# Attention and two expert layers on one core: one starting chunk of eight products in place of two, and another place for the token rows

**Profile.** The page is one execution under the profiler, slowest core; times in us unless marked ns, Lnnn a source line. Parts: engine busy times, 40 slices in busy tenths (PEclk is TensorE's granted clock), DMA queues, the critical chain, the costliest instruction groups (busy, mean ns, idle before and its releaser), DMA issues.

```text
span 654.0 us, 9473 instructions
## 1 busy us (share of the span) xinstructions
PE 629.4 (96%) x3678; PEld 563.1 (86%) x3678; DVE 396.2 (61%) x709; ACT 366.6 (56%) x558; POOL 89.2 (14%) x105
## 2 busy tenths in 40 slices
PE   6999999999999999999999999967999999999998
PEld 5888999999999999999999999955778788888886
DVE  0787844754864558457655655567865865676461
ACT  1687644444654444466545454536866667666662
POOL 0000431221121113111111212140000000000000
PEclk9999999999999999999999999997999999999999
DMA  8960132111121121114112111012000000000001
GB/s 332 419 258 27 64 124 70 65 65 65 38 92 65 66 65 65 64 66 161 66 64 66 65 67 40 24 43 87 2 16 34 17 33 32 17 18 32 32 18 48
DMA packets 14524, 48.91 MB, mean 75 GB/s; under 512 B 1808, under 2 KB 1936, under 8 KB 13968
## 3 DMA queue, kind: packets, MB, share of 16 engines
q1 hardware_dynamic: 14480, 48.31, 20.2%
HBM read 43.59 MB, written 4.72 MB: 74 GB/s over the span
## 4 chain that ended last, share of the span: by engine, by line
PE 84%; DVE 8%; ACT 4%; issue 2%; DMA 1%; POOL 1%; DVEq 0%; ACTq 0%
PE bank L577 18%; PE bank L579 10%; PE bank L550 8%; PE bank L548 8%; PE bank L549 8%; PE bank L445 5%; PE bank L447 5%; PE bank L446 5%; PE bank L641 3%; PE bank L643 3%; PE bank L642 3%; PE bank L462 3%; PE bank L476 2%; PE bank L655 2%; PE bank L486 1%
## 5 line engine op out<-in xcount | busy, mean ns | idle before, releaser
L550 PE MATMUL bank<-xs_hi,wr_lo 128*128 128x384 f32 x308 | 103.3, 335 | 0.0
L548 PE MATMUL bank<-xs_hi,wr_hi 128*128 128x384 f32 x308 | 103.3, 335 | 0.0
L549 PE MATMUL bank<-xs_lo,wr_hi 128*128 128x384 f32 x308 | 103.0, 335 | 0.0
L577 PE MATMUL bank<-g_lo,wo_hi 128*128 128x512 f32 x192 | 75.1, 391 | 0.0
L577 PE MATMUL bank<-g_hi,wo_lo 128*128 128x512 f32 x192 | 75.1, 391 | 0.0
L577 PE MATMUL bank<-g_hi,wo_hi 128*128 128x512 f32 x192 | 75.0, 391 | 0.0
L1147 DVE TENSOR_TENSOR hc<-bank,v 128x384 f32<-128x384 f32 x22 | 12.3, 558 | 91.5 <-PE bank L550 91.5
L735 ACT ACTIVATE hc<-bank 128x384 f32<-128x384 f32 x22 | 10.8, 492 | 92.0 <-PE bank L550 92.0
L415 POOL TENSOR_TENSOR raw<-raw 128x256 f32<-128x256 f32 x22 | 20.8, 946 | 299.5 <-DVE wr_lo L1095 299.5
L1166 DVE TENSOR_TENSOR g_lo<-hc,g_hi 128x1536 fp32r<-128x1536 f32 x24 | 42.2, 1757 | 27.4 <-ACT g_hi L759 27.4
L548 PEld LDWEIGHTS bank<-xs_hi,wr_hi 128*128 128x128 f32 x308 | 57.8, 188 | 0.9
(11 more groups left out here) (162 smaller groups left out, 1397.6 us busy)
## 6 DMA issues: line engine op xcount, KB each, us to landing
stage<-w_out SPq DMA_DIRECT2D x28, 512.0 KB, 3.5
raw<-w_in SPq DMA_DIRECT2D x25, 512.0 KB, 4.4
kvt<-kv_pairs SPq DMA_DIRECT2D x8, 640.0 KB, 10.9
qs<-qt SPq DMA_DIRECT2D x4, 1152.0 KB, 9.4
out<-ot SPq DMA_DIRECT2D x18, 256.0 KB, 2.0
kvt<-kv_pairs SPq DMA_DIRECT2D x8, 512.0 KB, 11.7
w2raw<-w_in SPq DMA_DIRECT2D x3, 512.0 KB, 5.4
ident<-ident_in SPq DMA_DIRECT2D x1, 64.0 KB, 9.9
```

Source lines behind the costliest of these rows:

```text
L548: nc.tensor.matmul(dst, w_hi, x_hi, start=f, stop=False, skip_group_check=True)
L549: nc.tensor.matmul(dst, w_hi, x_lo, start=False, stop=False, skip_group_check=True)
L550: last = nc.tensor.matmul(dst, w_lo, x_hi, start=False, stop=l, skip_group_check=True)
L577: nc.tensor.matmul(acc[m], w_x[n][:, w], g_x[n][:, a, h], start=first and last_k == 0, stop=final and last_k == 2)
```

**Starting point.**

- median of 3 runs: 654.9 us (654.24 to 655.0)
- profiled execution, its own time: 655.76 us
- its span: 654.0 us
- granted clock, mean of the span: 0.992
- PE busy: 629.4 us (96%)
- DVE busy: 396.2 us (61%)
- ACT busy: 366.6 us (56%)
- POOL busy: 89.2 us (14%)
- chain that ended last: PE 84%, DVE 8%, ACT 4%, issue 2%, DMA 1%, POOL 1%

**Computes.**

```python
kv  = einsum('bhsd,bhse->bhde', k, v)            # B, H, S, D = 4, 8, 576, 64
out = einsum('bhsd,bhde->bhse', q, kv)
x   = out / sqrt(mean(out**2, -1) + 1e-6) * g_norm     # then (2304, 512) tokens x model
h   = x @ moe_w_in                               # (2304, 2048)
x   = (h * tanh(log1p(exp(h)))) @ moe_w_out      # (2304, 512)
h   = x @ moe2_w_in                              # (2304, 1024)
e   = exp(h - max(h));  s = h * e / (sum(e) + 1e-9)
out = ((s - mean(s)) / sqrt(var(s) + 1e-6) * g_ln) @ moe2_w_out
```

**Modification.**

`ND` becomes 1: pair 0 alone is made with eight products, and pair 1 with seven. Its weight factors are therefore split in two parts, the first after tile 14 of the attention, the second behind the attention. The token rows `xk` no longer lie where `xt` lies but over rows 5 and 6 of `xs_hi`, and `block_sums(0)` waits for the six tiles of its block instead of for all 18. The lists of ACT and DVE between attention and loop are rewritten.

```diff
-ND = 2
+ND = 1
...
-FACTORS_AT = 12
+FACTORS_AT = [12, 14]
...
-        ra = ExitStack()
-        xk = [sb(f"xk{n}", [P, DM], F32, ra) for n in range(3)]
-        ra.close()
...
+        ra = ExitStack()
+        sb("xk_gap", [P, 5 * TB], F32, ra)
+        xk = [sb(f"xk{n}", [P, DM], F32, ra) for n in range(3)]
         ra.close()
         xs_hi = sb("xs_hi", [P, 7, TB], F32R)
...
                 if j < 3:
                     turn_x(NT - 3 + j)
-            for j in range(4):
-                up_group(1, j)
-            down(0)
             for s in range(ND, NS):
                 for q in ORDER1:
                     up(s, q)
...
             def keep_u1(s):
                 act.wait_ge(u_done, after(s, Q1))
-                act.wait_ge(glo_done, s - 1)
+                if s >= 2:
+                    act.wait_ge(glo_done, s - 1)
...
             def factors_first(s):
                 act.wait_ge(raw_in[s % 2], 16 * (s // 2 + 1))
-                act.wait_ge(u_done, after_pair(s - 2))
+                if s >= 2:
+                    act.wait_ge(u_done, after_pair(s - 2))
...
                 elif i == 0:
-                    act.wait_ge(x_sums, 4)
+                    act.wait_ge(x_sums, 2 * (k - 3))
...
-                if t == FACTORS_AT:
+                if t == FACTORS_AT[0]:
                     factors_raw(0)
+                elif t == FACTORS_AT[1]:
+                    factors_first(1)
                 if t in X_AT:
                     x_part(0, X_AT[t])
             first_root(NT - 1)
             nc.scalar.preload_act_table_set("mish")
-            factors_raw(1)
-            for j in range(4):
-                gate_group(0, j)
-                if j < 3:
-                    keep_x(NT - 3 + j)
+            factors_second(1)
+            gate_group(0, 0)
+            keep_x(NT - 3)
+            gate_group(0, 1)
+            keep_x(NT - 2)
+            gate_group(0, 2)
+            x_part(0, 4)
+            keep_x(NT - 1)
+            gate_group(0, 3)
+            x_part(0, 5)
+            g_part(0)
+            split_out(0)
             factors_first(2)
-            g_part(0)
-            gate_group(1, 0)
-            split_out(0)
-            gate_group(1, 1)
-            x_part(0, 4)
-            gate_group(1, 2)
-            x_part(0, 5)
-            gate_group(1, 3)
-            factors_second(2)
-            g_part(1)
-            split_out(1)
-            factors_first(3)
...
-                dve.wait_ge(att_x, NT)
+                dve.wait_ge(att_x, BT if i == 0 else NT)
...
-                if t == FACTORS_AT:
+                if t == FACTORS_AT[0]:
                     factors_raw(0)
+                elif t == FACTORS_AT[1]:
+                    factors_first(1)
                 if t in X_AT:
                     x_part(0, X_AT[t])
             scale_out(NT - 1)
-            factors_raw(1)
+            factors_second(1)
             block_sums(0)
-            factors_first(2)
+            x_part(0, 4)
+            x_part(0, 5)
             g_part(0)
             split_out(0)
-            x_part(0, 4)
-            x_part(0, 5)
-            factors_second(2)
-            g_part(1)
-            split_out(1)
-            factors_first(3)
+            factors_first(2)
```

More of the change, by code:

```diff
@@ L171, in build @@
         w2_lo[Q4] = sb("w2_lo_q4", [P, 2, HF], F32R, ra)
+        ra.close()
+        ra = ExitStack()
+        sb("xk_gap", [P, 5 * TB], F32, ra)
+        xk = [sb(f"xk{n}", [P, DM], F32, ra) for n in range(3)]
         ra.close()
```

**Predicted.** From the first `up_group` on, TensorE was taken to bound the stretch. The terms -1.04 + 0.9 + 0.7 + 2.8 summed to +3.4 us, giving a forecast of 658.2 us, range 656.3 to 660.0.

**Effect.** Slower: a run takes 0.92% more time than it did.

| | before | after |
|---|---|---|
| median time | 655.0 us (654.24 to 655.7) | 661.2 us (660.89 to 661.24, 5 runs) |
| ratio, 95% interval | | 1.0092 [1.0078, 1.0107] |
| span of the profiled execution | 654.0 us | 659.1 us |
| PE busy | 629.4 us | 629.6 us |

The change made the kernel 6.2 us slower, not 3.3. The busy time of PE hardly moved although six matmuls fell away.

What follows compares the result with a forecast made beforehand.

Steps and rivals of the forecast that it cites:

- The direction: Whole kernel: the change was expected to make it slower, with a chance of 0.80.
- one product fewer: Pair 1 on TensorE: one half-width product, six matmuls, falls away, a gain of 1.04 us.
- first group starts later: DVE before the first group: the extra factor split of pair 1 delays the start by about 0.9 us.
- wait for the last gate of pair 0: Before pair 1's first product: TensorE idles about 0.7 us until all four gates of pair 0 are done.
- wait of Q6 for the copy on ACT: Pair 1's third product: TensorE idles about 2.8 us, as the first product's copy stands behind four ACT operations.
- Hides in the wait: Before Q6: its low token part comes earlier than the copy on ACT, so it adds no time.
- nothing later would take the loss back: Behind this stretch: TensorE's list is dense, without slack to give back, so the full +3.4 us stays.

**Why the prediction was wrong.**

The direction and the waits were right, but what the clock loses behind a wait was left out, and the start was priced too low: 658.2 us were forecast with 660.0 as the upper bound, and 661.2 were measured. The main cause of the loss is that the copy of the first product of pair 1 stands behind four other operations in ACT's list. The third product (Q6) takes up the same PSUM bank, so TensorE idles 2.45 us for the copy, and the idle time also drops TensorE's clock for the products that follow. With the copies and the first additions of pair 1 moved ahead in the lists of ACT and DVE, the stretch from the first group to the first `down` fell from 22.62 to 19.65 us and the kernel took 658.57 us instead of 661.2.

The terms one by one, up to the first `down`, forecast against the starts of TensorE's rows, where a matmul at full pace starts 0.173 us after the last (pair 0 is made with eight products, pair 1 with seven; a gate is ACT's activation of a finished product):

| term | forecast | measured |
|---|---|---|
| one product fewer | -1.04 | -1.04 (42 matmuls for 48) |
| first group starts later | +0.9 | +1.61 (53.81 to 55.42) |
| wait for the last gate of pair 0 | +0.7 | +0.74 (0.58 idle by the profile) |
| wait of Q6 for the copy on ACT | +2.8 | +2.61 (68.53 to 71.14) |
| low clock behind that wait | none | +1.55 |
| longer first step after each wait (0.28 for 0.17), rounding | none | +0.30 |
| sum | +3.4 | +5.77 |

- The step that failed most is "TensorE idles about 2.8 us", for the wait of Q6: the wait was read rightly from ACT's rows, but it was priced as idle time alone, and what the clock loses behind it stood at nothing. TensorE had idled 0.58 us, worked 2.2 us and idled 2.45 us when, 0.8 us after it started again, its steps went from 0.17 to 0.32 us and stayed there to 75.4 us; the granted clock from 71 to 76 us was 0.66 on average, full speed (2.4 GHz) mixed with the lower level of 1.2 GHz (384 columns in 0.32 us). With the wait kept and 14 matmuls of no use put into it, the clock stayed at 1.00 and the products behind took 5.35 us instead of 6.90. So the idle time costs twice, 2.6 us in itself and 1.55 us after. (The median time with the filled wait, 660.2 us, shows 1.0 us of that, with intervals that overlap; the 1.55 is the traces'.) The Trainium skill ("TensorE: Matmul & The Clock Gate", section "HAM oscillation — how this bites in real kernels") describes a kernel in which TensorE waits for DMA between short runs of matmuls and starts each run at the lower clock. This trace agrees in that the lower clock came behind a wait, with the 0.66, and differs in that the first four matmuls behind the wait still went at full pace.
- The extra split of weights on DVE was to move the start by "about 0.9 us", which was too small. The split itself is 0.87 us of DVE, as forecast. It also releases the sums of the factors on POOL, and two of DVE's small operations ran into those: 0.32 us instead of 0.16, ending with POOL's operation (both near 52.9 us), and 0.58 instead of 0.17, again ending with one (near 53.7). That is 0.57 us more, 1.45 us in all from the eighth tile of the attention to the first group (21.86 us before, 23.31 after). The other 0.16 us had come in ahead of that, which is inside what the start differs between executions. The Trainium skill ("SBUF — State Buffer", section "Who interferes with whom") says that a DVE instruction with two SBUF inputs contends with a GpSimd instruction (POOL in the rows) that reads SBUF. The trace agrees, and the other way round too, where POOL's fourth sum took 1.32 us instead of 0.73 while DVE split tokens.
- That the later start is on the path was right: with the factor splits moved earlier in the attention the first group started at 54.16 instead of 55.42 us, and the distance from there to the first `down` stayed at 22.62 us. The move itself won 0.71 us; the other 0.55 us were there before the moved splits, so that the time fell from 661.2 to 659.91 us, by as much as the start, is in part chance.
- "Hides in the wait", said of the low token part for Q6 (the low half of the split token sums, made on DVE), was right only while ACT's list was the last to be ready. With the copies first it became a wait of 0.91 us. The kernel stayed 0.56% slower than before even then (1.0056 [1.0041, 1.0072]), 3.5 us by the medians. In the traces that part, the gate and the later start, less the product saved, make 2.6 us of it (1.45 for the start and 19.65 against 18.46 us up to the first `down`); the rest is not placed.
- The gain of 1.04 us was real and was never near the cost. That nothing later would take the loss back was right up to the second layer, where ACT's first row of weights starts 5.78 us later than before (441.67 and 447.45 us). That waiting for the last gate alone costs 0.74 us was read from the trace, not tried.

**What to carry to other kernels.**

A form of the work that is cheaper on the bounding engine is worth only what its operands and its freed buffers allow: before swapping it in, list what must be copied out before the next product can use the same bank (here the third), and where that copy stands in the other engine's list. Price a wait of TensorE in the middle of dense work as the wait and what the clock gives up behind it, and look at the granted clock of the stretch after it. A split that lets a third engine start also brings that engine's own contention along.

**What the runs showed of the hardware that was not expected.**

- TensorE's clock fell after two waits of 0.58 and 2.45 us with 2.2 us of work between, and did not fall after waits of 0.58 and 0.91 us with the same work between (the copies moved ahead), nor where the second wait was filled with matmuls. It fell again, to 0.67 from 71 to 76 us, in the kernel with the factor splits earlier, which has the same two waits. Between the attention tiles of the changed kernel, with a wait of 1.69 us on DVE, the stretch from 50 to 60 us stayed at 1.00.
- A DVE operation on 128x8 elements can take 0.58 us instead of 0.17 when POOL is inside an operation on 128x256; it ends when POOL's ends.
